# Slots of the last 256 tokens in buffers of their own, and another order of scatters, gathers and gate partials

## The chip, the cores and the metric

The kernel runs on one core of a Trainium2 chip. The time is device microseconds of one execution, from launch to end; the median of three runs of the kernel before is 1163.93 us (1163.17 to 1165.42). The engines are named as in the profile: PE (matmuls), PEld (its weight loads), DVE (vector), ACT (scalar), POOL (GpSimd, which also issues all indirect DMAs), SP (which issues the plain DMAs).

## The reference

Three parts follow each other: a cross attention between 512 tokens and 32 state rows for each of 8 x 8 heads, a gated network without routing, and a network of eight experts to which every token is routed by the largest gate logit. 4608 rows of 512 values go through the second and third part.

```
xread = softmax(x @ state.T / 8) @ state           # 8 x 8 heads, 512 rows of 64
sread = softmax(state @ x.T / 8) @ x               # 8 x 8 heads, 32 rows of 64
x = rows of [xread, sread]                         # 4608 x 512
x = (x @ w_a) * (x @ w_b) @ w_out                  # w_a, w_b: 512 x 1536
logits = x @ w_gate                                # 512 x 8
e_idx = argmax(logits); gate_w = softmax(logits)[e_idx]
eom = sigmoid(x @ w_output_gate)
for e in range(8):                                 # w1[e]: 512 x 1024, w2[e]: 1024 x 512
    mask = e_idx == e
    out[mask] = gate_w[mask] * eom[mask, e] * (relu(x[mask] @ w1[e]) @ w2[e])
```

## The kernel before

Every matmul of the two networks is done as three fp32r products (high times high, high times low, low times high; `three`, L1361 to L1365), so each operand has a high and a low half. ACT makes the high half, DVE or POOL the low half by a subtraction.

**First network, passes (b, f).** The rows go in nine batches: b = 0 to 7 are the 512 tokens of a batch, b = 8 the 256 rows of `sread`. For each batch there are 12 steps f. In step (b, f) PE computes two banks of 128 hidden columns (`stage_a` into PA and PB, 12 matmuls each when b = 8) and then, for the step before, the product with `w_out` (`stage_b`, 12 matmuls). Between them ACT copies PA, DVE multiplies (`g_sb`, L1203), ACT makes `ghi`, POOL `glo` (L605). The first half of a step needs the halves of its weights: `wlo_done` counts what POOL's `w_low` (L550 to L555) has made. The time of a step's parts is set by PE unless one of these waits.

**Steps laid between.** `steps(b, f)` puts small PE jobs into this stream, and the other engines follow the same list. For the gate logits of a batch, DVE splits its result into three bf16 parts, 128 columns c at a time (`y_parts`, L1037 to L1054, three DVE instructions), and PE multiplies them with the gates. For batch 7 this is done a quarter at a time in b = 8: job `LGP` number n (n = 0, 1, 2, matmuls L1427, x12) stands in the middle of `stage_b` of step `LG_PART[n]` = 4, 5, 7, and the fourth quarter in step 8. PE waits there for `yp_ready`. DVE's quarters c = 0 to 3 stand in its own stream in steps 3, 4, 6, 7 (`y_part`). In b = 8 POOL also issues the gathers of the first two blocks of the experts (`gather_early`), which DVE transposes in steps 6 and 9 (`turn_early`, L1142).

**Routing.** `route(b)` finds each token's expert, `placed(b)` (L1091 to L1125) its slot: a slot number `slot_i`, a value `rowx` for the table `slot_x` (which row of x to gather), and a pair `row2` for the table `slots` (which row of out to scatter to, and the scale). POOL scatters them with indirect DMAs, one for each 128 tokens: `scatter_x(b)` (L557 to L564) and `scatter_rows(b)` (L566 to L571). The three small buffers are the same for all batches, so `placed(b)` waits before it writes them until all earlier scatters have landed (L1104 to L1106). `placed(8)`, of two tiles, is the last; after it DVE computes how many blocks of 128 slots each expert has (`counts_ready`, L1282), and which table column belongs to which block (`columns`).

**Second network, blocks k.** A block is 128 slots of one expert. Blocks 0 to 3 belong to expert 0 and are known without the last batch: blocks 0 and 1 are the early ones, blocks 2 and 3 are gathered by `gather_known` (L630 to L637) into the one buffer `xg`; blocks from 4 on by `gather_x(q)` with k = q + 2 (L658 to L672), which reads the whole table `xid` and, for rows and scales, `meta`. SP loads these two from the tables in DRAM: `xid` when all `slot_x` scatters have landed (L526 to L529), `meta` when all `slots` scatters have (L530, L531). Each block is four gathers of 128 rows of 128 values, a transpose on DVE (`turn_x(k)`, L1167), `xs_hi` on ACT and `xs_lo` on DVE (L1302), then PE. After `counts_ready` ACT scales block 0 (`finish(0)`), and then makes `xs_hi` of block 2. POOL's order between the networks is written out at L651 to L656, and the loop over blocks at L681 to L683.

The stream of an engine is in order: what waits holds all behind it.

Of the kernel before, what the change touches and what calls it, by code (L numbers as in the profile page):

```python
# [48 lines left out]
TURN_EARLY = (6, 9)  # L49
LG_PART = (4, 5, 7)  # L50
LOW_LATE = {8: (10, 11)}
# [28 lines left out]
def build(nc, x_t, x_n, st_t, st_first, w_ab, w_o, gates, w1, w2, consts, ident_in, no_rows, no_x, out):  # L80
# [4 lines left out]
    with ctx:  # L85
# [113 lines left out]
        slot = sb("slot", [P, 4], F32)  # L199
        slot_i = sb("slot_i", [P, 4], I32)  # L200
        slot_q = sb("slot_q", [P, 4], I32)
# [11 lines left out]
        bcol = sb("block_column", [1, BLOCKS], I32)  # L213
        row2 = sb("row2", [P, 4, 2], F32)
        rowx = sb("rowx", [P, 4], F32)
        part = sb("part", [P, 4], I32)
# [324 lines left out]
        def _(pool):  # L541
# [15 lines left out]
            def scatter_x(b):  # L557
                if b == 0:
                    pool.wait_ge(slotx_clear, 16)
                pool.wait_ge(slots_ready, b + 1)  # L560
                pool.sem_inc(rows_seen, 1)
                for t in range(tiles_of(b)):
                    pool.indirect_dma_start(slot_x, bass.IndirectOffsetOnAxis(ap=slot_i[:, t:t + 1], axis=0),  # L563
                                            rowx[:, t:t + 1], None).then_inc(slotx_stored, 16)  # L564

            def scatter_rows(b):  # L566
                if b == 0:
                    pool.wait_ge(slots_clear, 16)
                for t in range(tiles_of(b)):
                    pool.indirect_dma_start(slots, bass.IndirectOffsetOnAxis(ap=slot_i[:, t:t + 1], axis=0),  # L570
                                            row2[:, t, :], None).then_inc(slots_stored, 16)  # L571

# [77 lines left out]

            gather_known(EARLY)  # L651
            scatter_rows(7)
            gather_known(EARLY + 1)
            scatter_x(8)
            scatter_y(1)
            scatter_rows(8)  # L656

            def gather_x(q):  # L658

                k = q + 2  # L660
                at_ = pool.value_load(bcol[0:1, bass.ds(column(k), 1)], min_val=0, max_val=E * COLS - 1)
                wait(pool, x_gathered, q * 64)
                pool.tensor_tensor(gcur[:, :].unsqueeze(2), xid[:, :, bass.ds(at_, 1)].bitcast(I32), part[:, :].unsqueeze(2),
                                   ALU.add).then_inc(gcur_set, 1)
                pool.tensor_copy(sidx[:, bass.ds(column(k), 1)], meta[:, bass.ds(at_, 1), 0].bitcast(I32))
                pool.tensor_copy(scales[:, bass.ds(column(k), 1)], meta[:, bass.ds(at_, 1), 1]).then_inc(meta_done, 1)
                pool.wait_ge(gcur_set, q)
                wait(pool, xr_done, k)
                pool.sem_inc(rows_seen, 1)
                for t in range(4):  # L670
                    pool.indirect_dma_start(xg[:, t * P:(t + 1) * P], None, x1, bass.IndirectOffsetOnAxis(  # L671
                        ap=gcur[:, t:t + 1], axis=0)).then_inc(x_gathered, 16)  # L672

            pool.wait_ge(y_stored, 36 * 16)
            pool.wait_ge(tables_ready, 1)
            pool.wait_ge(xid_loaded, 4 * 16)
            pool.wait_ge(meta_loaded, 16)
            pool.wait_ge(counts_ready, 1)
# [259 lines left out]
        def _(dve):  # L938
# [152 lines left out]
            def placed(b):  # L1091
# [11 lines left out]
                link(V.tensor_reduce(slot[:, 0:nt], tmp2[:, 0:nt, :], AX.X, ALU.add))  # L1103
                if b:  # L1104
                    dve.wait_ge(slots_stored, 64 * b)
                    dve.wait_ge(slotx_stored, 64 * b)  # L1106
# [618 lines left out]
```

## Time and profile before

| | |
|---|---|
| median of three runs | 1163.93 us |
| profiled execution, its own time | 1163.46 us |
| its span, first to last instruction | 1161.6 us |
| PE busy | 1129.1 us (97%) |
| DVE, ACT, POOL busy | 599.9, 430.7, 480.8 us |
| mean granted TensorE clock | 0.990 |
| PE busy from 50 to 680 us | 627.33 of 630 us |
| PE busy from 680 to 760 us | 68.06 of 80 us |
| PE busy from 760 to 1161 us | 388.77 of 401 us |

The first network ends at about 707 us, the experts' loop begins at about 731 us. Times in the rows are from the start of the span. A granted clock of 1.00 is TensorE's higher level (2.4 GHz), 0.50 its lower one (1.2 GHz). A matmul's duration in the rows includes its way through the array, and the next one begins earlier; how fast PE goes is read from the distance of two starts.

### The profile page before, as it was taken

To read this page: it belongs to the slowest core of one execution; us is meant where nothing else is said; L and a number is where in the kernel's file an instruction comes from. 1 tells how busy PE (TensorE), PEld (TensorE's weight loads), DVE (VectorE), ACT (ScalarE), POOL (GpSimd) and SP (SyncE) were. 2 spreads that over 40 slices of the span, in tenths; PEclk is the share of its full clock that TensorE was granted. 3 is DMA by queue.
4 is the path that set the end of the run, shared out by engine and by line. 5 is a ranking of instruction groups with operands and counts; after the bars stand their busy time and mean duration, and the time that the engine had idled before them with its cause. 6 is when DMAs were issued, how large, how long until landed. Compare 5 with 4: busy or idle time off the path is not lost.

```text
span 1161.6 us, 19503 instructions
## 1 busy us (share of the span) xinstructions
PE 1129.1 (97%) x7245; PEld 901.0 (78%) x7246; DVE 599.9 (52%) x1115; ACT 430.7 (37%) x803; POOL 480.8 (41%) x563
## 2 busy tenths in 40 slices
PE   8999999999999999999999999699999999999997
PEld 4777776777767777777777999499788788888887
DVE  3475756647558466575474476622643725216121
ACT  2444324324343343343343543412643634225221
POOL 1442214224142141242363676544545545455443
PEclk8999999999999999999999999999999999999999
DMA  7554423523534334223432345521551915111111
GB/s 268 187 186 159 126 95 110 167 90 109 148 112 130 125 109 146 92 93 110 145 109 92 104 151 178 173 80 50 177 183 61 319 38 187 45 45 47 43 46 39
DMA packets 62278, 141.54 MB, mean 122 GB/s; under 512 B 9248, under 2 KB 29600, under 8 KB 55136
## 3 DMA queue, kind: packets, MB, share of 16 engines
q1 hardware_dynamic: 51120, 118.22, 30.8%
q0 software_dynamic: 11088, 22.35, 6.1%
q8 instruction: 48, 0.79, 0.3%
q14 instruction: 22, 0.18, 0.1%
HBM read 122.67 MB, written 19.13 MB: 122 GB/s over the span
## 4 chain that ended last, share of the span: by engine, by line
PE 85%; POOL 4%; issue 3%; DMA 3%; DVE 3%; ACT 1%; POOLq 0%; DVEq 0%; SPq 0%; ACTq 0%
PE bank L1363 27%; PE bank L1365 25%; PE bank L1364 25%; PE bank L1394 5%; DMA xg<-x_rows,gather_cur 1%; DVE weights L1161 1%; POOL glo L605 1%; PE bank L1407 1%; PE bank L1427 1%; POOL slot_rows L570 1%; PE bank L1358 1%; POOL slot_x L563 1%; DMA slot_rows<-row,slot_i 1%; PE bank L1613 1%; DMA xt_in<-x_t 1%
## 5 line engine op out<-in xcount | busy, mean ns | idle before, releaser
L605 POOL TENSOR_TENSOR glo<-g_sb,ghi 128x512 fp32r<-128x512 f32 (+1 forms) x108 | 134.6, 1246 | 403.2 <-ACT ghi L691 402.7
L671 POOL DMA_INDIRECT xg<-x_rows,gather_cur x140 | 143.2, 1023 | 94.7 <-issue 87.8
L1363 PE MATMUL bank<-ghi,w_out 128*128 128x512 f32 (+1 forms) x432 | 173.4, 401 | 0.7 <-POOL glo L605 0.6
L1365 PE MATMUL bank<-ghi,w_out 128*128 128x512 f32 (+1 forms) x432 | 164.5, 381 | 0.0
L1364 PE MATMUL bank<-glo,w_out 128*128 128x512 f32 (+1 forms) x432 | 163.2, 378 | 0.0
L1363 PE MATMUL bank<-aT_hi,state_w 128*128 128x512 f32 x384 | 152.7, 398 | 1.0 <-DVE aT_lo L998 1.0
L1364 PE MATMUL bank<-aT_lo,state_w 128*128 128x512 f32 x384 | 149.6, 390 | 0.0
L1365 PE MATMUL bank<-aT_hi,state_w 128*128 128x512 f32 x384 | 149.6, 389 | 0.0
L1203 DVE TENSOR_TENSOR g_sb<-bank,a_sb 128x512 f32<-128x512 f32 (+1 forms) x108 | 70.9, 657 | 144.5 <-PE bank L1365 119.1
L691 ACT ACTIVATE a_sb<-bank 128x512 f32<-128x512 f32 (+1 forms) x108 | 61.9, 573 | 199.7 <-PE bank L1365 199.7
L1363 PEld LDWEIGHTS bank<-ghi,w_out 128*128 128x128 f32 x432 | 81.4, 188 | 57.6 <-issue 44.4
L1363 PE MATMUL bank<-xs_hi,weights 128*128 128x256 f32 x384 | 109.9, 286 | 10.9 <-DVE xs_lo L1302 10.9
L1363 PE MATMUL bank<-weights,ht_hi 128*128 128x512 f32 x296 | 118.0, 399 | 1.5 <-DVE ht_lo L1297 1.0
L1365 PE MATMUL bank<-weights,ht_lo 128*128 128x512 f32 x296 | 115.6, 390 | 0.0
L1364 PE MATMUL bank<-weights,ht_hi 128*128 128x512 f32 x296 | 115.5, 390 | 0.0
L1364 PE MATMUL bank<-xs_lo,weights 128*128 128x256 f32 x384 | 109.4, 285 | 0.0
L1365 PE MATMUL bank<-xs_hi,weights 128*128 128x256 f32 x384 | 109.4, 285 | 0.0
L1339 DVE SCALAR_TENSOR_TENSOR ht_lo<-bank,ht_hi 128x512 fp32r<-128x512 f32 x48 | 33.2, 692 | 138.8 <-ACT ht_hi L926 138.8
L691 ACT ACTIVATE ghi<-g_sb 128x512 fp32r<-128x512 f32 (+1 forms) x108 | 66.0, 611 | 97.1 <-DVE g_sb L1203 97.1
L1365 PEld LDWEIGHTS bank<-ghi,w_out 128*128 128x128 f32 x432 | 81.5, 189 | 16.7
L1364 PEld LDWEIGHTS bank<-glo,w_out 128*128 128x128 f32 x432 | 81.7, 189 | 13.0
L1363 PEld LDWEIGHTS bank<-aT_hi,state_w 128*128 128x128 f32 x384 | 72.1, 188 | 19.1 <-issue 1.7
(197 smaller groups left out, 2133.0 us busy)
## 6 DMA issues: line engine op xcount, KB each, us to landing
w_ring<-w_ab SPq DMA_DIRECT2D x48, 1024.0 KB, 4.9
raw<-w SPq DMA_DIRECT2D x30, 1024.0 KB, 6.1
xn_in<-x_n SPq DMA_DIRECT2D x16, 512.0 KB, 3.5
x_rows<-y_sb SPq DMA_DIRECT2D x32, 256.0 KB
xt_in<-x_t SPq DMA_DIRECT2D x7, 1024.0 KB, 5.2
w_raw<-w_ab SPq DMA_DIRECT2D x8, 512.0 KB, 6.0
w_out_raw<-w_o POOLq DMA_DIRECT2D x12, 256.0 KB, 4.9
xg<-x_rows,gather_cur POOLq DMA_INDIRECT x140
```

The costliest lines, as they stand in the source:

```text
L563: pool.indirect_dma_start(slot_x, bass.IndirectOffsetOnAxis(ap=slot_i[:, t:t + 1], axis=0), rowx[:, t:t + 1], None).then_inc(slotx_stored, 16)
L570: pool.indirect_dma_start(slots, bass.IndirectOffsetOnAxis(ap=slot_i[:, t:t + 1], axis=0), row2[:, t, :], None).then_inc(slots_stored, 16)
L605: pool.tensor_tensor(glo[:, f % 2, 0:cols], g_sb[:, 0:cols], ghi[:, f % 2, 0:cols].bitcast(F32), ALU.subtract).then_inc(g_split, 1)
L671: pool.indirect_dma_start(xg[:, t * P:(t + 1) * P], None, x1, bass.IndirectOffsetOnAxis(ap=gcur[:, t:t + 1], axis=0)).then_inc(x_gathered, 16)
L691: return nc.scalar.activation(dst, src, ACT.Copy)
L1161: V.tensor_tensor(W[:, a + HALF:a + HALF + PIECE], raw[:, n, :], W[:, a:a + PIECE].bitcast(F32), ALU.subtract).then_inc(w2_split[n // 4], 1)
L1203: V.tensor_tensor(g_sb[:, 0:cols], PB[:, 0:cols], a_sb[:, 0:cols], ALU.mult).then_inc(g_done, 1)
L1339: V.scalar_tensor_tensor(out=ht_lo[:, 2 * q:2 * q + 2, :, :].rearrange("p j b t -> p (j b t)"), in0=PS[2 + q % 2][:, :], scalar=0.0, in1=h ...
L1363: T.matmul(acc, hi_s, hi_m, start=start, stop=False)
L1364: T.matmul(acc, hi_s, lo_m, start=False, stop=False)
L1365: return T.matmul(acc, lo_s, hi_m, start=False, stop=stop)
L1394: last = T.matmul(banks[q][j * NS:(j + 1) * NS, :], st_in[rows, b % 2, j, :], moving[rows, j, :], start=True, stop=True)
```

## The change

Four things are changed.

1. `LG_PART` is (5, 6, 7) instead of (4, 5, 7): the gate jobs of quarters 0 and 1 of batch 7 stand one step later in PE's stream. DVE's and ACT's streams stay as they are.
2. `slot_i`, `row2` and `rowx` exist twice; the second set is used by batch 8 alone, and `placed(8)` doesn't wait for scatters.
3. `scatter_x(8)` stands ahead of `gather_known(3)` in POOL's stream instead of behind it.
4. In `gather_x` the four gathers stand ahead of the copies to `sidx` and `scales`, and the wait for `meta` stands ahead of these copies instead of ahead of the loop.

```
-LG_PART = (4, 5, 7)
+LG_PART = (5, 6, 7)
...
-        slot_i = sb("slot_i", [P, 4], I32)
+        slots_i = [sb("slot_i", [P, 4], I32), sb("slot_i_last", [P, 2], I32)]
...
-        row2 = sb("row2", [P, 4, 2], F32)
-        rowx = sb("rowx", [P, 4], F32)
+        rows2 = [sb("row2", [P, 4, 2], F32), sb("row2_last", [P, 2, 2], F32)]
+        rowsx = [sb("rowx", [P, 4], F32), sb("rowx_last", [P, 2], F32)]
...
 # scatter_x(b), scatter_rows(b): slots_i[b // 8], rowsx[b // 8], rows2[b // 8] in place of the one set
...
             gather_known(EARLY)
             scatter_rows(7)
+            scatter_x(8)
             gather_known(EARLY + 1)
-            scatter_x(8)
             scatter_y(1)
             scatter_rows(8)
...
                                    ALU.add).then_inc(gcur_set, 1)
-                pool.tensor_copy(sidx[:, bass.ds(column(k), 1)], meta[:, bass.ds(at_, 1), 0].bitcast(I32))
-                pool.tensor_copy(scales[:, bass.ds(column(k), 1)], meta[:, bass.ds(at_, 1), 1]).then_inc(meta_done, 1)
                 pool.wait_ge(gcur_set, q)
                 wait(pool, xr_done, k)
                 pool.sem_inc(rows_seen, 1)
                 for t in range(4):
                     pool.indirect_dma_start(xg[:, t * P:(t + 1) * P], None, x1, bass.IndirectOffsetOnAxis(
                         ap=gcur[:, t:t + 1], axis=0)).then_inc(x_gathered, 16)
+                pool.wait_ge(meta_loaded, 16)
+                pool.tensor_copy(sidx[:, bass.ds(column(k), 1)], meta[:, bass.ds(at_, 1), 0].bitcast(I32))
+                pool.tensor_copy(scales[:, bass.ds(column(k), 1)], meta[:, bass.ds(at_, 1), 1]).then_inc(meta_done, 1)
...
             pool.wait_ge(xid_loaded, 4 * 16)
-            pool.wait_ge(meta_loaded, 16)
...
+                slot_i, row2, rowx = slots_i[b // 8], rows2[b // 8], rowsx[b // 8]
-                if b:
+                if 0 < b < 8:
                     dve.wait_ge(slots_stored, 64 * b)
                     dve.wait_ge(slotx_stored, 64 * b)
```

PE's stream in the middle of `stage_b` for step (8, 3), before (a row is line, operation, written tile <- read tiles, shape; `wg_115` and `y1p` are the gates and the bf16 parts of batch 7):

```order
L1364 MATMUL bank<-glo,w_out 128x256
L1365 MATMUL bank<-ghi,w_out 128x256
L1427 MATMUL bank<-wg_115,y1p 128x48 x12
L1363 MATMUL bank<-ghi,w_out 128x256
L1364 MATMUL bank<-glo,w_out 128x256
```

The same place of the changed kernel, whose lines are one further on:

```order
L1365 MATMUL bank<-glo,w_out 128x256
L1366 MATMUL bank<-ghi,w_out 128x256
L1364 MATMUL bank<-ghi,w_out 128x256
L1365 MATMUL bank<-glo,w_out 128x256
L1366 MATMUL bank<-ghi,w_out 128x256
```

The twelve gate matmuls of quarter 0 are gone from here; they now stand in the next `stage_b`, where those of quarter 1 stood, and those of quarter 1 in the one after it, which had none.

POOL's stream between the two networks, from the scatters of batch 7's rows to the first gather of the loop, before (the names in brackets are the semaphores that a row waits for):

```order
L570 DMA slot_rows<-row_150,slot_i 38912x2 x4
L636 DMA xg<-x_rows,gather_early 128x128 [waits xr_done,x_gathered,b_done]
L636 DMA xg<-x_rows,gather_early 128x128 x3
L563 DMA slot_x<-rowx,slot_i 38912x1 [waits slots_ready]
L563 DMA slot_x<-rowx,slot_i 38912x1
L679 TENSOR_LOAD block_counts [waits meta_loaded,xid_loaded,counts_ready,tables_ready,y_stored]
L663 TENSOR_TENSOR gather_cur<-x_rows,part 128x4
L665 COPY scatter_rows<-meta 128x1
L666 COPY scales<-meta 128x1
L671 DMA xg<-x_rows,gather_cur 128x128 [waits gcur_set,xr_done]
```

The same rows of the changed kernel:

```order
L570 DMA slot_rows<-row_151,slot_i 38912x2 x4
L563 DMA slot_x<-rowx_last,slot_i_last 38912x1 [waits slots_ready]
L563 DMA slot_x<-rowx_last,slot_i_last 38912x1
L636 DMA xg<-x_rows,gather_early 128x128 [waits xr_done,x_gathered,b_done]
L636 DMA xg<-x_rows,gather_early 128x128 x3
L679 TENSOR_LOAD block_counts [waits xid_loaded,counts_ready,tables_ready,y_stored]
L663 TENSOR_TENSOR gather_cur<-x_rows,part 128x4
L669 DMA xg<-x_rows,gather_cur 128x128 [waits gcur_set,xr_done]
L669 DMA xg<-x_rows,gather_cur 128x128 x3
L672 ISA [waits meta_loaded]
```

Block 3's four gathers now stand behind the wait for the last slots, and the wait for `meta` behind block 4's gathers. Left out in both pieces are `scatter_y(1)` and the two scatters of `scatter_rows(8)`, which stand ahead of L679 as before.

## Rows read from the trace of the kernel before

**Rows 1.** PE's longest group of waits, whole span; columns: waited for, us in total, times, longest us.

```profile
PE bank L1363 <- DVE xs_lo L1302: 13.4, 6, 7.6
```

**Rows 2.** Timeline of PE: start us, us, instruction, [idle before <- releaser].

```profile
674.25 0.64 PE L1427 MATMUL bank<-wg,y1p 128*128 128x48 bf16 x12 [2.06 <-DVE y1p L1054]
...
685.85 0.28 PE L1363 MATMUL bank<-x_hi,w_hi 128*128 128x256 f32 x1
...
731.66 0.50 PE L1363 MATMUL bank<-weights,xs_hi 128*128 128x512 f32 x1 [2.45 <-DVE xs_lo L1302]
...
744.90 0.50 PE L1363 MATMUL bank<-weights,ht_hi 128*128 128x512 f32 x1 [0.72 <-DVE ht_lo L1297]
...
755.60 0.55 PE L1363 MATMUL bank<-xs_hi,weights 128*128 128x256 f32 x1 [7.65 <-DVE xs_lo L1302]
```

**Rows 3.** Stretches: us, busy us of PE, PEld, DVE, ACT, POOL; granted clock, DMA share, GB/s.

```profile
674.70:677.60 2.90, 2.90 (x18) 2.90 (x16) 0.89 (x1) 1.75 (x4) 2.88 (x4) 0.50 0.97 366
...
731.60:735.90 4.30, 4.24 (x12) 3.30 (x12) 2.91 (x10) 2.40 (x5) 2.98 (x3) 0.60 0.70 206
...
740.00:748.00 8.00, 6.87 (x30) 4.67 (x28) 4.84 (x9) 5.28 (x11) 5.02 (x6) 1.00 0.97 366
```

**Rows 4.** DMA issues from 673 to 674 us: count, median us from issue to landing.

```profile
xg_early<-x_rows,gather_early POOLq DMA_INDIRECT x1, 6.5
```

**Rows 5.** Timeline of DVE in the last pass of the first network.

```profile
666.92 2.56 DVE L1045 TENSOR_TENSOR y1r<-yT,y1p 128x512 f32<-128x512 f32 x1
...
669.98 4.12 DVE L1054 TENSOR_TENSOR y1p<-y1r,y1p 128x512 bf16<-128x512 f32 x1
...
680.24 0.70 DVE L1142 STREAM_TRANSPOSE xr_early<-xg_early 128x512 f32<-128x512 f32 x1
...
682.43 1.66 DVE L1054 TENSOR_TENSOR y1p<-y1r,y1p 128x512 bf16<-128x512 f32 x1
...
686.72 0.69 DVE L1054 TENSOR_TENSOR y1p<-y1r,y1p 128x512 bf16<-128x512 f32 x1
```

**Rows 6.** Timeline of POOL in the same stretch.

```profile
666.39 2.53 POOL L554 TENSOR_TENSOR w_lo<-w_raw,w_hi 128x512 fp32r<-128x512 f32 x2
...
671.03 2.52 POOL L554 TENSOR_TENSOR w_lo<-w_raw,w_hi 128x512 fp32r<-128x512 f32 x2
...
675.67 2.52 POOL L554 TENSOR_TENSOR w_lo<-w_raw,w_hi 128x512 fp32r<-128x512 f32 x2
```

**Rows 7.** Timeline of DVE from the last ranks to block 4.

```profile
725.61 0.17 DVE L1111 CAST rowx<-cst 128x2 int32<-128x2 f32 x1 [4.98 <-DMA slot_rows<-row,slot_i]
...
733.81 0.69 DVE L1167 STREAM_TRANSPOSE xr<-xg 128x512 f32<-128x512 f32 x1
...
744.16 0.68 DVE L1297 TENSOR_TENSOR ht_lo<-bank,ht_hi 128x512 fp32r<-128x512 f32 x1
...
751.57 0.71 DVE L1167 STREAM_TRANSPOSE xr<-xg 128x512 f32<-128x512 f32 x1 [6.73 <-DMA xg<-x_rows,gather_cur]
```

**Rows 8.** Timeline of POOL from the last scatters to block 4's gather.

```profile
721.87 0.98 POOL L636 DMA_INDIRECT xg<-x_rows,gather_early  x1 [0.30 <-issue]
...
727.93 1.01 POOL L563 DMA_INDIRECT slot_x<-rowx,slot_i  x1 [1.27 <-DVE row L1125]
...
741.78 2.52 POOL L663 TENSOR_TENSOR gather_cur<-x_rows,part 128x4 int32<-128x4 int32 x1 [6.58 <-issue]
...
745.14 1.00 POOL L671 DMA_INDIRECT xg<-x_rows,gather_cur  x1 [0.59 <-issue]
```

**Rows 9.** Chain of waits, the same stretch: start us, us, what.

```profile
720.60 4.93 DMA slot_rows<-row,slot_i
...
739.97 0.51 POOLq L679
...
748.95 2.53 DMA xg<-x_rows,gather_cur
```

More of the change, by code:

```diff
@@ L49 @@
 TURN_EARLY = (6, 9)
-LG_PART = (4, 5, 7)
+LG_PART = (5, 6, 7)
 LOW_LATE = {8: (10, 11)}
@@ L562, in scatter_x @@
                 for t in range(tiles_of(b)):
-                    pool.indirect_dma_start(slot_x, bass.IndirectOffsetOnAxis(ap=slot_i[:, t:t + 1], axis=0),
-                                            rowx[:, t:t + 1], None).then_inc(slotx_stored, 16)
+                    pool.indirect_dma_start(slot_x, bass.IndirectOffsetOnAxis(ap=slots_i[b // 8][:, t:t + 1], axis=0),
+                                            rowsx[b // 8][:, t:t + 1], None).then_inc(slotx_stored, 16)
             def scatter_rows(b):
@@ L569, in scatter_rows @@
                 for t in range(tiles_of(b)):
-                    pool.indirect_dma_start(slots, bass.IndirectOffsetOnAxis(ap=slot_i[:, t:t + 1], axis=0),
-                                            row2[:, t, :], None).then_inc(slots_stored, 16)
+                    pool.indirect_dma_start(slots, bass.IndirectOffsetOnAxis(ap=slots_i[b // 8][:, t:t + 1], axis=0),
+                                            rows2[b // 8][:, t, :], None).then_inc(slots_stored, 16)
             def early_rows():
@@ L652, in _ @@
             scatter_rows(7)
+            scatter_x(8)
             gather_known(EARLY + 1)
-            scatter_x(8)
             scatter_y(1)
@@ L664, in gather_x @@
                                    ALU.add).then_inc(gcur_set, 1)
-                pool.tensor_copy(sidx[:, bass.ds(column(k), 1)], meta[:, bass.ds(at_, 1), 0].bitcast(I32))
-                pool.tensor_copy(scales[:, bass.ds(column(k), 1)], meta[:, bass.ds(at_, 1), 1]).then_inc(meta_done, 1)
                 pool.wait_ge(gcur_set, q)
@@ L672, in gather_x @@
                         ap=gcur[:, t:t + 1], axis=0)).then_inc(x_gathered, 16)
+                pool.wait_ge(meta_loaded, 16)
+                pool.tensor_copy(sidx[:, bass.ds(column(k), 1)], meta[:, bass.ds(at_, 1), 0].bitcast(I32))
+                pool.tensor_copy(scales[:, bass.ds(column(k), 1)], meta[:, bass.ds(at_, 1), 1]).then_inc(meta_done, 1)
             pool.wait_ge(y_stored, 36 * 16)
@@ L1103, in placed @@
                 link(V.tensor_reduce(slot[:, 0:nt], tmp2[:, 0:nt, :], AX.X, ALU.add))
-                if b:
+                slot_i, row2, rowx = slots_i[b // 8], rows2[b // 8], rowsx[b // 8]
+                if 0 < b < 8:
                     dve.wait_ge(slots_stored, 64 * b)
```

7 lines of the change are left out of this document (3 added, 4 removed).

## The prediction, made before the changed kernel had run

> **What bounds the kernel now.** I read the table of busy times first: PE is busy 97% of the span, but only 68.06 of the 80 us from 680 to 760, between the two networks. So the change is worth what it gives back to PE there. Next the waits of PE: the largest group is on `xs_lo`, 13.4 us in six waits, the longest 7.6 us [rows 1]. The timeline of PE puts the places in order [rows 2]: 2.06 us before the gate matmuls of quarter 1 at 674.25, 2.45 us before block 2 at 731.66, 7.65 us before block 4 at 755.60. The sum is 12.2 us idle. An idle PE also loses afterwards: from 674.70 to 677.60 the granted clock was 0.50, the lower level, so half of 2.9 us, 1.45 us, is lost; from 731.60 to 735.90 it was 0.60 [rows 3]. After the wait of 0.72 us at 744.90 it stayed at 1.00 (the stretch from 740 to 748). Last the chain of waits with the timelines of DVE and POOL, to see what ends each wait.
>
> I count times on the trace's own axis. S is by how much PE comes earlier out of the first network; all later times are then S earlier, and I leave S out until the sum.
>
> **Part 1, the gate jobs one step later.** The wait at 674.25 is for `y1p`, which DVE ended at 669.98 + 4.12 = 674.10 [rows 5]. With job 1 a step later PE runs on: the last six matmuls of the `stage_b`, 0.72 us at 0.12 from start to start (the pace of these matmuls at full clock), from 672.0 to 672.8. Then step (8, 6) needs the low halves of `w_low(7)`, which POOL ends at 671.03 + 2.52 = 673.55 [rows 6]. So a wait of 0.9 us takes the place of the 2.06, short enough by the 0.72 us above to leave the clock alone. From 673.65: 24 matmuls 2.88, a `stage_b` with its gate job 1.75 (1.44 and 0.31), 24 matmuls 2.88, half a `stage_b` 0.72: PE is at job 2 at 681.9. Before, it came there at about 684.7.
>
> Job 2 needs quarter 2, and that does not come earlier. In DVE's stream it stands behind `turn_early(0)`, and this waits for the gather issued at 673.71, which took 6.5 us to land [rows 4], at 680.2; DVE began at 680.24 [rows 5] though it shows no idle time there. SP had issued the loads ahead of it before the removed wait. So quarter 2 begins at 680.9 as before. Before, it ended at 682.43 + 1.66 = 684.09, with POOL's work on `w_low` beside it. Now POOL is earlier: `w_low(8)` ends at 675.67 + 2.54 = 678.2 [rows 6], then glo 0.75 and `w_low(9)` 2.53, to 681.5. While POOL did such a pair at 666.39, DVE's first instruction of a quarter took 2.56 us and ended 0.56 after it [rows 5, 6]; so here it ends at 682.05, and two more of at most 0.69, as the one at 686.72 [rows 5], end at 683.4. PE waits from 681.9 to 683.6, 1.7 us, ends the `stage_b` in 1.03 and begins step (8, 8) at 684.6 instead of 685.85 [rows 2]: 1.2 us earlier. If the clock falls in this wait as at 674.7, 1.45 us of that go. It fell after 2.06 and not after 0.72; 1.7 lies between. If the quarter ends at 684.09 as before and the clock falls, S is (685.85 − 684.24 − 1.03) − 1.45 = −0.85. I take S = 0.5, the middle of 1.2 with and without the fall; ends −0.85 and 1.2. Job 0 a step later meets data that are there since 665.5, and costs nothing.
>
> **Part 2, buffers of their own.** DVE stood 4.98 us at 725.61 until the scatter issued at 720.60 had landed, 4.93 us later [rows 7, 9]. That wait goes whole, since the slots of batch 8 are ready 4.98 us before. All that follows on DVE and ACT moves by it: block 2's `xs_lo` would let PE start at 731.66 − 4.98 = 726.7, and PE is done with the early blocks only at 729.2. So this wait of PE (2.45 us) and its slow stretch, 0.4 of 4.3 = 1.7 us, are gone. What is late next: DVE's own chain. From `turn_x(3)` at 733.81 to the end of block 2's second `ht_lo` at 744.84, 11.03 us, DVE is nearly all busy with expert 1's weights, and PE waits for that `ht_lo` [rows 2, 7]: it ended at 744.16 + 0.68. So a gain at block 2 is kept only as far as `turn_x(3)` comes earlier.
>
> **Part 3, scatter ahead of gather.** The slots are ready at 722.15, and POOL, free at 721.87 [rows 8], keeps its distance of 0.8 us: scatters 722.95 to 725.25, instead of 727.93. Block 3's four gathers, 1.28 us apart, stood at 721.87 and now start at 725.5; the last starts at 729.4. To landing the trace has 2.53 us on a free queue, 4.93 and 6.5 behind loads [rows 4, 9]; the load of `xid` now runs beside. So `turn_x(3)` is at 731.9 to 735.9, and I take 733, 3.6 us after the last issue, between the first two. `ht_lo` then ends at 744.0 instead of 744.84. The gain of part 2 is for the most part handed to this wait: PE will idle before block 3's `down` instead of before block 2. POOL ends the four gathers at 730.35, where `scatter_y(1)` finds its data, and the last two scatters end at 735.2 as before. `xid` lands 5 us earlier, at about 731.
>
> **Part 4, gathers ahead of the copies and of meta.** Before, POOL was idle from 735.2 (741.78 − 6.58) to 739.97 for `meta`, and needed 1.81 us more for the loads of registers before the index addition at 741.78 [rows 8, 9]. Now it begins at 735.4 and is there at 737.2. The addition took 2.52 us instead of its usual 0.21, while DVE ran its subtractions on weights; the gathers began 0.84 us after its end, 0.3 of it for the two copies. Now it falls into the six subtractions that follow `turn_x(3)`, to 738.6. So the first gather starts at 738.0 (free) to 739.5, late end 740.3; I take 738.8, against 745.14. The last starts 3.8 later, at 742.6. Its landing was 2.53 us before [rows 9], when the loads of weights ended at about 749. Now it stands among them: the DMA engines are 97% busy from 740 to 748 [rows 3], and behind such loads it was 4.93 and 6.5. I take 4.9: landed at 747.5. Ends: 741.8 + 2.53 = 744.3 and 744.1 + 6.5 = 750.6. From `turn_x(4)` at 751.57 to PE at 755.60 are 4.03 us [rows 2, 7]. Block 4 starts at 751.5 instead of 755.60: 4.1 us earlier, ends 1.0 and 7.2. PE's wait there stays about as long as 4 us, and so does the slow stretch behind it.
>
> The Trainium skill has a price for the landing ("DMA: Bandwidth & Descriptors", section "Anatomy of one DMA — SWDGE (gpsimd) path"): 2.0 us and the bytes at 436 GB/s, for these 64 KB an estimate of 2.15 us. The 2.53 us of rows 9 agree, the 6.5 us of rows 4 do not. By that rule the landing hides nothing of the gain, and the time would be that of the first rival below.
>
> It also speaks against the moved addition ("SBUF — State Buffer", section "Who interferes with whom"): a DVE instruction with two SBUF inputs and a GpSimd instruction that reads SBUF exclude each other, and the second waits until the first finishes. By that the addition would lose one subtraction of some 0.6 us; here it lost 2.3 us over four of them, so the row asks more than the rule. The sum would be 0.4 us better by the rule.
>
> In the later blocks the copies stood 0.3 us ahead of the gathers. PE's remaining waits on `xs_lo` are 3.3 us in four; I take nothing, at most 1.2 us. The rows and scales that now come later are for a block two ahead of the one being scaled.
>
> **The sum.** 0.5 + 4.1 = 4.6 us. The profiled execution took 1163.46 us, so 1158.9; the median of the runs is 0.47 above it: 1159.3 us. Ends of the terms: 1.2 + 7.2 = 8.4 us, and −0.85 + 1.0 = 0.15 us.
>
> **Rivals.** First, the gathers land as on a free queue, at 744.3 or soon after, and the clock holds at job 2: 8.4 us, 1155.5. For it: the 2.53 us; before, too, the first of the four were issued under 97% load. Against it: 6.5 us, measured where a gather stood behind loads just issued.
>
> Second, the gain is eaten: the gathers land only with the weights and the clock falls at job 2. Then 0.2 to 2 us, about 1162.7. For it: rows 4.
>
> Third, slower: quarter 2 becomes what the removed wait was. If POOL's subtractions get ahead of DVE's last instruction too, it takes 4.12 us as at 669.98 instead of 0.69, quarter 2 ends 3.4 us after my late end, and S is −0.85 − 3.4 = −4.25. With block 4 at 1.7 earlier the kernel is 2.5 us slower, 1166.5. It decides from the point where −S is larger than the gain before block 4. Against it: POOL has only `w_low(9)` left and then must itself wait for DVE's `g_sb`. The other way to a loss, block 3's late gather, sets in where `turn_x(3)` + 11.03 + 4.03 passes 755.60 + 0.5, that is, at 741.0; my late end is 735.9.
>
> That the change does not act is no case: the wait of 4.98 us needs the shared buffer.
>
> **How the numbers follow.** Forecast 0.52 (1157.5 to 1161.3 by itself), first rival 0.25, second 0.15, third 0.08. A difference of 0.2%, 2.3 us, is about what a measurement of this kernel tells from none. Faster: 0.52 + 0.25 + 0.06 of the second = 0.83; same: the rest of the second and a little of the third, 0.10; slower 0.07. The range goes from 1154.8, the first rival with 0.7 us in the later blocks, to 1162.3.
>
> **What would show it.** DVE has no wait at L1111's place; PE no wait before block 2, but one of 2 to 4 us before block 3's `down`; a wait of about 1 us before step (8, 6) on `w_lo` and one of 1 to 2 us at job 2 on `y1p`; the first L669 gather 6 us earlier against the scatter of the last rows, landing 4 to 5 us after its last issue; PE's wait before block 4 about 4 us. I am wrong if that wait is gone, if `turn_early(0)` begins well before 680, or if the time from 760 on changes by more than 1 us.

## The result, and the profile after

Times are medians in us; n is the number of runs.

| | us | lowest to highest | n |
|---|---|---|---|
| before | 1164.98 | 1163.17 to 1165.71 | 9 |
| changed | 1161.11 | 1156.44 to 1162.77 | 9 |
| ratio | 0.9959 | [0.9947, 0.997] | |

The changed kernel is faster by 4.8 us by the ratio (3.5 to 6.2 by its interval), 3.9 between the medians. The forecast was 1159.3, with a range of 1154.8 to 1162.3. The measured time is 1.8 us above the forecast, and 1.05 of that is the kernel before, whose median rose from 1163.93 to 1164.98 with six more runs. The profiled execution of the changed kernel is the slowest of its nine: 1162.77 us, with a span of 1160.9. The trace therefore shows a gain of only 0.7 us against the profiled execution of before (1163.46), and its parts must be read with care.

The first care is the axis. The first `g_sb` of the span, ahead of everything that was changed, stands later in the changed kernel. The rows are of DVE; first before, then changed (start us, us, instruction, idle before):

```profile
24.64 0.69 DVE L1203 TENSOR_TENSOR g_sb<-bank,a_sb 128x512 f32<-128x512 f32 x1 [2.53 <-PE bank L1365]
```

```profile
26.47 0.69 DVE L1204 TENSOR_TENSOR g_sb<-bank,a_sb 128x512 f32<-128x512 f32 x1 [4.10 <-PE bank L1366]
```

The stretch from 20 to 30 us says why. The last three columns are the granted clock, the DMA share and GB/s; before, then changed:

```profile
20.00:30.00 10.00, 9.02 (x64) 5.51 (x63) 3.96 (x6) 5.12 (x10) 4.39 (x5) 1.00 0.39 136
```

```profile
20.00:30.00 10.00, 9.03 (x47) 6.28 (x46) 3.51 (x6) 4.65 (x9) 2.54 (x3) 0.83 0.23 75
```

PE was busy for the same 9.0 us, at a clock of 0.83 instead of 1.00, and got through 47 matmuls instead of 64. Of the gap of 1.84 us, 0.26 was there when the first matmul of this product started (21.57 and 21.83); the other 1.58 came while the clock was low, from 22 to 26 us. The gap stands unchanged up to 668 us (`glo` starts at 665.71 in the one and 667.55 in the other). So 1.84 is subtracted from a time of the changed kernel to compare it with the rows of before. Where I compare with a time in the prediction, which left S out, I subtract 0.38, which is 1.84 less the measured S of 1.46 (below).

PE's waits in the changed kernel answer to [rows 1] (waited for: us in total, times, longest us):

```profile
PE bank L1364 <- DVE xs_lo L1303: 9.0, 5, 6.0
PE bank L1364 <- DVE ht_lo L1298: 4.2, 2, 3.8
...
PE bank L1428 <- DVE y1p L1054: 1.1, 1, 1.1
```

The wait on `xs_lo` went from 13.4 to 9.0 us and a wait on `ht_lo` of 3.8 is new. The timeline of PE gives the places, in the order of [rows 2]:

```profile
675.53 0.36 PE L1364 MATMUL bank<-x_hi,w_hi 128*128 128x256 f32 x1 [0.47 <-POOL w_lo L554]
...
685.14 0.46 PE L1428 MATMUL bank<-wg,y1p 128*128 128x48 bf16 x12 [1.07 <-DVE y1p L1054]
...
686.23 0.28 PE L1364 MATMUL bank<-x_hi,w_hi 128*128 128x256 f32 x1
...
740.10 0.76 PE L1364 MATMUL bank<-weights,ht_hi 128*128 128x512 f32 x1 [3.81 <-DVE ht_lo L1298]
...
754.99 0.55 PE L1364 MATMUL bank<-xs_hi,weights 128*128 128x256 f32 x1 [5.98 <-DVE xs_lo L1303]
```

Three stretches of the changed kernel, in the columns of [rows 3]:

```profile
685.00:688.00 3.00, 2.86 (x33) 2.89 (x34) 2.93 (x5) 2.11 (x5) 1.71 (x2) 1.00 0.03 5
740.10:743.00 2.90, 2.90 (x8) 2.21 (x8) 2.90 (x6) 0.00 (x0) 2.59 (x2) 0.50 0.92 331
740.00:748.00 8.00, 7.90 (x25) 6.37 (x26) 4.85 (x8) 2.67 (x5) 6.52 (x7) 0.63 0.98 353
```

Behind the wait of 1.07 us at 685.14 the granted clock stayed at 1.00. Behind the wait of 3.81 us it was 0.50, the lower level.

Part 1: the first step after quarter 2 starts at 686.23, on before's axis at 684.39 instead of 685.85. S is 1.46 us. DVE's side of quarter 2 and its work from the last slots on (answers to [rows 5] and [rows 7]):

```profile
681.46 0.71 DVE L1143 STREAM_TRANSPOSE xr_early<-xg_early 128x512 f32<-128x512 f32 x1 [2.36 <-DMA xg_early<-x_rows,gather_early]
682.10 1.71 DVE L1045 TENSOR_TENSOR y1r<-yT,y1p 128x512 f32<-128x512 f32 x1
...
684.30 0.69 DVE L1054 TENSOR_TENSOR y1p<-y1r,y1p 128x512 bf16<-128x512 f32 x1
...
721.77 0.17 DVE L1112 CAST rowx_last<-cst 128x2 int32<-128x2 f32 x1
...
733.39 0.71 DVE L1168 STREAM_TRANSPOSE xr<-xg 128x512 f32<-128x512 f32 x1 [3.32 <-DMA xg<-x_rows,gather_early]
735.65 3.70 DVE L1131 TENSOR_TENSOR weights<-raw,weights 128x512 fp32r<-128x512 f32 x6 [1.55 <-ACT weights L691]
739.27 0.68 DVE L1298 TENSOR_TENSOR ht_lo<-bank,ht_hi 128x512 fp32r<-128x512 f32 x1
739.87 1.28 DVE L1131 TENSOR_TENSOR weights<-raw,weights 128x512 fp32r<-128x512 f32 x2
741.07 2.49 DVE L1162 TENSOR_TENSOR weights<-raw,weights 128x512 fp32r<-128x512 f32 x4
743.48 0.68 DVE L1303 TENSOR_TENSOR xs_lo<-xr,xs_hi 128x512 fp32r<-128x512 f32 x1
...
751.00 0.71 DVE L1168 STREAM_TRANSPOSE xr<-xg 128x512 f32<-128x512 f32 x1 [5.80 <-DMA xg<-x_rows,gather_cur]
```

The wait of 4.98 us at `rowx` is gone. POOL's timeline holds the surprise (answers to [rows 8]):

```profile
724.01 0.97 POOL L563 DMA_INDIRECT slot_x<-rowx_last,slot_i_last  x1 [2.20 <-DVE row_last L1126]
...
726.55 0.98 POOL L636 DMA_INDIRECT xg<-x_rows,gather_early  x1 [0.30 <-ACT y_sb L884]
...
730.40 0.95 POOL L636 DMA_INDIRECT xg<-x_rows,gather_early  x1 [0.30 <-issue]
...
736.03 0.35 POOL L663 TENSOR_TENSOR gather_cur<-x_rows,part 128x4 int32<-128x4 int32 x1
737.22 1.17 POOL L669 DMA_INDIRECT xg<-x_rows,gather_cur  x1 [0.84 <-POOL gather_cur L663]
738.70 1.48 POOL L669 DMA_INDIRECT xg<-x_rows,gather_cur  x1 [0.30 <-issue]
740.49 4.49 POOL L669 DMA_INDIRECT xg<-x_rows,gather_cur  x1 [0.31 <-issue]
745.28 0.94 POOL L669 DMA_INDIRECT xg<-x_rows,gather_cur  x1 [0.30 <-issue]
```

The third of block 4's gathers took 4.49 us to issue where the fourth took 0.94. The chain of waits has all of it on the path, with the landing behind it (the answer to [rows 9]):

```profile
740.49 4.49 POOL xg L669
744.98 0.30 issue
745.28 5.63 DMA xg<-x_rows,gather_cur
```

SP issued three loads of weights (1 MB each) beside these gathers, two from 738.32 on and one at 743.58.

### The profile page after: what moved, and what is told of

Read it like the earlier page. It is cut to its first block, busy times and chain, and to the rows that moved or that the text cites. A ratio compares the mean times of both kernels' runs of the same rounds, so it can differ in the third digit from the quotient of the medians.

```text
span 1160.9 us, 19502 instructions
## 1 busy us (share of the span) xinstructions
PE 1130.3 (97%) x7245; PEld 902.2 (78%) x7246; DVE 598.9 (52%) x1115; ACT 430.3 (37%) x803; POOL 482.5 (42%) x563
## 4 chain that ended last, share of the span: by engine, by line
PE 85%; POOL 4%; DVE 3%; issue 3%; DMA 2%; ACT 1%; DVEq 0%; POOLq 0%; SPq 0%; ACTq 0%
PE bank L1364 27%; PE bank L1366 25%; PE bank L1365 25%; PE bank L1395 5%; DVE weights L1162 1%; DMA xg_early<-x_rows,gather_early 1%; PE bank L1408 1%; POOL glo L605 1%; PE bank L1428 1%; PE bank L1614 1%; PE bank L1359 1%; POOL slot_x L563 1%; DMA xt_in<-x_t 1%; POOL xg L669 1%; POOL xg L636 1%
## 5 line engine op out<-in xcount | busy, mean ns | idle before, releaser
L669 POOL DMA_INDIRECT xg<-x_rows,gather_cur x140 | 146.4, 1046 | 107.3 <-DVE xr L1168 63.2
```

## The experiments

Each kernel was run beside the kernel before on the same chip. "Block 4" below is PE's start of block 4 less the first `g_sb` of the same trace, which takes the start's jitter out: 730.96 before (755.60 − 24.64), 728.52 changed. From block 4 to the last instruction all fourteen traces take 405.1 to 406.6 us, so the kernels differ in what lies ahead of it.

| label | us | lowest to highest (n) | before | ratio and interval | block 4 |
|---|---|---|---|---|---|
| e1_gate_jobs_only | 1162.52 | 1161.87 to 1163.87 (11) | 1165.07 | 0.998 [0.9971, 0.9989] | 729.17 |
| e2_without_gate_jobs | 1160.1 | 1158.91 to 1164.13 (6) | 1165.07 | 0.9958 [0.9946, 0.997] | 730.78 |
| e3_gather_first | 1161.48 | 1158.92 to 1162.41 (5) | 1165.07 | 0.9964 [0.9951, 0.9977] | 727.64 |
| e4_copies_first | 1161.61 | 1160.98 to 1162.96 (6) | 1165.07 | 0.9969 [0.9957, 0.998] | 728.09 |
| e5_loads_held | 1155.99 | 1154.62 to 1158.54 (5) | 1164.58 | 0.9925 [0.9911, 0.9938] | 724.98 |
| e6_quarter_first | 1159.57 | 1158.41 to 1161.59 (5) | 1164.58 | 0.9961 [0.9947, 0.9975] | 726.30 |
| e7_gather_first_loads_held | 1158.14 | 1157.21 to 1158.24 (5) | 1164.58 | 0.9944 [0.993, 0.9957] | 724.14 |
| e8_transpose_behind_weights | 1157.96 | 1157.36 to 1158.21 (5) | 1164.58 | 0.9942 [0.9928, 0.9955] | 724.93 |
| e9_all_three | 1154.14 | 1152.4 to 1154.31 (5) | 1164.45 | 0.9905 [0.9891, 0.9918] | 720.49 |
| e10_changed_again | 1160.23 | 1158.83 to 1161.62 (6) | 1164.45 | 0.9962 [0.9949, 0.9975] | 727.28 |
| e11_no_subtractions_beside | 1160.9 | 1160.36 to 1162.14 (7) | 1164.45 | 0.9969 [0.9958, 0.998] | 727.19 |
| e12_before_loads_held | 1164.78 | 1163.83 to 1166.08 (10) | 1164.45 | 1.0003 [0.9994, 1.0012] | 730.77 |

**Gate jobs alone.** The kernel before with

```
-LG_PART = (4, 5, 7)
+LG_PART = (5, 6, 7)
```

> The kernel before with the gate jobs at (5, 6, 7) and nothing else. Theory (the parts add up, each removes its own wait): PE comes 1.4 us earlier to step (8, 8), as in the changed kernel's trace (685.85 against 686.25 - 1.84 of start), and since the whole chain to block 4 hangs on the end of the first network, the time is 1.4 us lower (1.2 to 3). Rival (the chain through the tables is bound by landings that do not move): the 1.4 us are absorbed in the wait before block 2 or 4 and the time is within 0.5 us of before.

The first expectation came in. The interval puts the gain at 1.3 to 3.4 us, 2.3 by the ratio. The waits are those of the changed kernel: 0.5 on `w_lo`, 1.1 on `y1p`. Block 4 is 1.8 us earlier. So the single change is worth more than the 0.5 that the prediction gave it, and all of it reaches the end.

**Changed without the gate jobs.** The same line turned back in the changed kernel.

> The changed kernel with the gate jobs back at (4, 5, 7). Theory (parts add up): 1.4 us (1.2 to 3) slower than the changed kernel, so 2.5 us faster than before; the wait of 2.06 us on y1p with its slow stretch is back. Rival: as the changed kernel.

The ratio is that of the changed kernel. The runs of this kernel spread over 5 us, and the profiled one (1164.13) is its slowest, with block 4 hardly earlier than before; its third gather took 4.49 us too. By the medians the gate jobs give 2.3 us alone and nothing on top of the rest; but the two ratios are each uncertain by some 1.3 us, so it is not shown that the 1.4 us are missing. What the gate jobs give is not lost at the held gather either: less the first `g_sb`, the third gather ends 1.7 us later here than in the changed kernel (745.51 − 25.26 against 744.98 − 26.47).

**Block 3's gather first.** The changed kernel with part 3 turned back:

```
-            scatter_x(8)
             gather_known(EARLY + 1)
+            scatter_x(8)
```

> The changed kernel with block 3's gather ahead of the scatter of the last slots, as before the change. Theory (block 3's late gather takes back what the own buffers give): the transpose of block 3 begins as soon as DVE is free, near 730 instead of 733.4, the wait of 3.8 us on ht_lo before block 3's down shrinks below 1 us, and xid lands at about 735 instead of 731, still ahead of the last scatter's end at 735; so block 4's gather starts no later and the time is 0 to 3 us lower than the changed kernel's. Rival (the scatter first is what lets block 4 start early): block 4's gather starts 3 us later and the time is 2 us higher.

Neither expectation came in: the time is that of the changed kernel. The wait before block 3's `down` is gone (0.3 us), `turn_x(3)` is at 728.63, and the wait before block 4 grows to 10.5 us. POOL now idles 3.85 us, most of it for `xid`, and its four gathers meet an idle DVE and take 0.94 to 0.98 each:

```profile
737.18 1.99 POOL L663 TENSOR_TENSOR gather_cur<-x_rows,part 128x4 int32<-128x4 int32 x1 [3.85 <-issue]
740.01 0.98 POOL L669 DMA_INDIRECT xg<-x_rows,gather_cur  x1 [0.84 <-POOL gather_cur L663]
741.29 0.96 POOL L669 DMA_INDIRECT xg<-x_rows,gather_cur  x1 [0.30 <-issue]
```

Less the first `g_sb`, the first gather starts 3.6 us later than in the changed kernel, and yet the four end 0.6 us earlier (744.76 − 25.63 against 746.22 − 26.47). Part 3 buys 3.6 us at the first gather and pays them back at the held gathers. This was the first sign that the hold belongs to DVE.

**Part 4 turned back.** In the changed kernel the copies and the wait for `meta` stand ahead of the gathers again, as in the first lines of the diff's last two pieces.

> The changed kernel with the copies and the wait for meta back ahead of the gathers. Theory (part 4 is what starts block 4's gather earlier, but its landing does not follow in full): first gather at about 742 to 745 instead of 737.2, all four of 0.95 us since DVE's burst is over, block 4 at most 1 to 2.5 us later than in the changed kernel. Rival (the wait for meta carries the whole gain): block 4 starts 5 us later and nothing is left of the gain but the 1.4 us of the gate jobs.

The addition starts at 740.43 and takes 2.41 us, the gathers start at 743.67 and take 0.94 to 0.99 each. Block 4 is 0.4 us earlier than in the changed kernel's first trace and 0.8 later than in its second (e10). The ratios give part 4 about 1 us, which their intervals don't tell from nothing. Less the first `g_sb`, it brings the first gather 7.0 us forward, into the run of subtractions that holds the third, so that the last gather comes only 2.8 us forward; and from its start to `turn_x(4)` it is 5.72 us with part 4 and 2.52 without, which takes these 2.8 back.

**Loads of weights held.** One wait on SP, ahead of the loop that loads the weights of expert 2 and on, lets them start only when block 4's rows have landed:

```
+            sp.wait_ge(x_gathered, 3 * 64)
             with sp.Fori(2, E) as e:
```

> The changed kernel, but SP loads expert 2's weights only when block 4's gather has landed. Theory (the gather's landing stands behind these 3 MB): the last of the four gathers lands about 2.5 us after its issue instead of 5.7, PE's wait before block 4 shrinks by 3 us or more, the time is 3 us lower than the changed kernel's; expert 2's weights are not needed before some 800 us, so nothing is given back. Rival (the landing hangs on POOL: the third gather is held 4.5 us by DVE's subtractions whatever the loads do): the third gather still takes 4.5 us and the time is lower by less than 1 us.

1155.99: 4.0 us faster than the changed kernel by the ratios, 4 to 5 by the medians. The third and the last gather of block 4, the transpose that waits for it, and PE's start of block 4:

```profile
739.27 4.50 POOL L670 DMA_INDIRECT xg<-x_rows,gather_cur  x1 [0.30 <-issue]
744.07 0.94 POOL L670 DMA_INDIRECT xg<-x_rows,gather_cur  x1 [0.30 <-issue]
```

```profile
746.71 0.71 DVE L1169 STREAM_TRANSPOSE xr<-xg 128x512 f32<-128x512 f32 x1 [2.89 <-DMA xg<-x_rows,gather_cur]
```

```profile
750.70 0.55 PE L1365 MATMUL bank<-xs_hi,weights 128*128 128x256 f32 x1 [3.77 <-DVE xs_lo L1304]
```

From the start of the last gather to the transpose it is 2.64 us instead of 5.72. The third gather still takes 4.50: the hold does not come from the loads. The loads start at 746.95 instead of 738.32 (9.4 us later, less the first `g_sb`), which costs nothing that the medians show.

**Quarter 2 first.** In DVE's stream of step (8, f) the changed kernel's `turn_early` stands behind the parts of the quarter instead of ahead:

```
-                    if b == 8 and f in TURN_EARLY:
-                        turn_early(TURN_EARLY.index(f))
                     for c in y_part(b, f):
                         y_parts(b - 1, c)
+                    if b == 8 and f in TURN_EARLY:
+                        turn_early(TURN_EARLY.index(f))
```

> The changed kernel with DVE's quarter 2 ahead of the transpose of early block 0 in step (8, 6). Theory (PE's wait of 1.1 us at gate job 2 comes from the landing of that gather, issued at the same point of POOL's stream): quarter 2 is done before PE comes, the wait is gone and the time is 1 us lower than the changed kernel's. Rival (the stretch after it is bound by POOL and the second early gather): the wait is gone but the time stays.

PE's wait of 1.1 us at job 2 is gone, as the profile of before said it would be (the quarter waited for the transpose's data). The ratio is that of the changed kernel; a gain of 1 us can't be told, so the runs don't decide between the two expectations.

**Block 3's gather first and loads held.** The edits of e3 and e5 together.

> The changed kernel with block 3's gather ahead of the last scatter, and the loads of expert 2 held as in the run before last. Theory (landing behind loads): gathers of block 4 at about 740 to 744 of 0.95 us, since DVE is idle then, landed by 747; PE's wait before block 4, 10.5 us in the variant without held loads, shrinks to 7, and the time is 2.5 us below that variant, at about 1159. Rival: the landing comes 5 us after the last issue also without loads, and the time stays.

1158.14, 2.3 us below e3 by the ratios, as the first expectation had it. It is 2.2 us slower than e5 by the medians, though its block 4 is 0.8 earlier in the one trace. The gathers run at 0.95 and land 2.66 us after the last start; but POOL idles 4.01 us, most of it for `xid`.

**Transpose behind the weights.** DVE transposes block 3's rows only after the six `w1_lo` that stood behind it:

```
                     w1_lo(n, par, e)
+                if not prev:
+                    turn_x(EARLY + 1)
                 ht(0, k)
...
-            turn_x(EARLY + 1)
             experts(dve, expert)
```

> The changed kernel with DVE's transpose of block 3 behind the first six subtractions of expert 1's weights instead of ahead of them. Theory (these six wait for nothing but stand behind a transpose that waits 3.3 us for its gather): the six run from about 730 to 734, the transpose follows at once, the wait of 3.8 us on ht_lo and the slow stretch behind it are gone; the index addition of block 4 no longer meets them, and the time is 2 us lower than the changed kernel's, or, if block 4's wait takes all of it, the same with that wait 3 to 5 us longer. Rival: the gathers start later because the transpose ends later than 734.1, and the time is higher.

1157.96, 2 to 3 us faster than the changed kernel. DVE fills its wait for block 3's rows with the six subtractions; PE's wait for `ht_lo` falls from 3.8 to 0.6 us. And DVE is through its run when the third gather starts:

```profile
737.44 1.49 POOL L669 DMA_INDIRECT xg<-x_rows,gather_cur  x1 [0.30 <-issue]
739.23 0.95 POOL L669 DMA_INDIRECT xg<-x_rows,gather_cur  x1 [0.30 <-DMA meta<-slot_rows]
```

The second gather stood beside the four `w2_lo`:

```profile
736.21 2.48 DVE L1162 TENSOR_TENSOR weights<-raw,weights 128x512 fp32r<-128x512 f32 x4
```

The rows land 6.13 us after the start of the last gather, behind the loads. This kernel takes the hold of the third gather away and keeps the late landing; e5 does the reverse; each gives a part. How much of e8's gain is the hold and how much PE's wait for `ht_lo` no run separates.

**All three.** The edits of e5, e6 and e8 in the changed kernel.

> The changed kernel with the loads of expert 2 held until block 4's gather has landed, the transpose of block 3 behind six of expert 1's subtractions, and quarter 2 ahead of the transpose of early block 0. Theory (three separate waits): gathers of block 4 of 0.95 to 1.5 us each from about 735, the last at 740, landed 3 us after it; PE's wait before block 4 falls from 7.6 to 4.5 us and the one at gate job 2 is gone; about 1154, 10 to 11 us below the kernel before. Rival (what remains is one chain that all three shorten): no better than the best single one, 1156.

1154.14: 10.3 us below before between the medians, 0.9905 [0.9891, 0.9918], and the best of all. POOL, DVE and PE:

```profile
738.33 0.94 POOL L670 DMA_INDIRECT xg<-x_rows,gather_cur  x1 [0.30 <-issue]
739.58 0.95 POOL L670 DMA_INDIRECT xg<-x_rows,gather_cur  x1 [0.30 <-issue]
```

```profile
742.16 0.71 DVE L1169 STREAM_TRANSPOSE xr<-xg 128x512 f32<-128x512 f32 x1 [3.17 <-DMA xg<-x_rows,gather_cur]
```

```profile
746.17 0.55 PE L1366 MATMUL bank<-xs_hi,weights 128*128 128x256 f32 x1 [4.11 <-DVE xs_lo L1304]
```

Neither the long hold nor the late landing is left (2.58 us). Block 4 is 10.5 us earlier than before by the traces, and the time follows it.

**The changed kernel again.** No edit.

> The changed kernel once more, on the same chip as the run above. Its nine times lie in two groups, 1156.4 to 1159.3 and 1161.1 to 1162.8. Theory: the third gather of block 4 is held 4.5 us by DVE in one group and not in the other, so a trace of a time under 1160 shows gathers of at most 1.5 us. Rival: the groups come from the clock's return in the first 30 us, 1.8 us between the profiled executions, and the trace shows the 4.5 us whatever its time.

1160.23 in six more runs. Its third gather took 4.49 us as well (at 739.02), in a run of 1160.03. Block 4 is 3.7 us earlier than before where the first trace had 2.4. So the first trace gives 1.2 us less than the second. The hold is there in both, and in e6 in a run of 1158.91; so nothing supports that it sets the slower runs apart. The fastest runs of the changed kernel (1156.4 to 1158.4) have no trace, and for them this stays open.

**No subtractions beside the gather.** For expert 1 the first four `w2_lo` stand behind `turn_x(4)`:

```
-                for n in w2[:W2_EARLY]:
+                held = w2[:W2_EARLY] if not prev else ()
+                for n in w2[:W2_EARLY] if prev else ():
                     w2_lo(n, par, e)
                 xs(k + 1)
                 ht(1, k)
                 turn_x(k + 2)
+                for n in held:
+                    w2_lo(n, par, e)
```

> The changed kernel with DVE's first four subtractions of expert 1's w2 moved behind the transpose of block 4, so that they don't run while POOL issues block 4's gathers. Theory (POOL's third gather of 4.5 us is held by DVE's uninterrupted subtractions): it takes 0.95 to 1.5 us, all four are issued by 742.5 instead of 746.2; but DVE then has eight subtractions between transpose and xs_lo, 2.5 us more, so the time stays within 2 us of the changed kernel's. Rival (POOL waits for room behind the loads of weights): the third gather still takes 4.5 us.

The third gather's issue falls from 4.49 to 2.08 us, by 2.41; the four moved subtractions take 2.49. POOL, then DVE:

```profile
739.85 2.08 POOL L669 DMA_INDIRECT xg<-x_rows,gather_cur  x1 [0.30 <-issue]
742.24 0.95 POOL L669 DMA_INDIRECT xg<-x_rows,gather_cur  x1 [0.30 <-issue]
```

```profile
739.23 1.28 DVE L1131 TENSOR_TENSOR weights<-raw,weights 128x512 fp32r<-128x512 f32 x2
740.42 0.69 DVE L1303 TENSOR_TENSOR xs_lo<-xr,xs_hi 128x512 fp32r<-128x512 f32 x1
```

The subtractions now stand between `turn_x(4)` and `xs_lo` (eight in a row, 4.90 us, instead of four), so the 2.4 are paid back there. There is no gain in time, but the length of the hold follows the length of the run.

**The kernel before with its loads held.** The wait of e5 in the kernel before.

> The kernel before with expert 2's loads held until block 4's gather has landed. Theory (in the kernel before the gathers are issued when the loads are nearly through, so there is little to win): the last gather, issued at 748.95, lands after 2.5 us as before, and the time is within 1 us of before. Rival (the loads delay the tables or the gathers there too): 2 us or more faster.

1.0003 [0.9994, 1.0012]: nothing. There the last gather starts when the loads are nearly done. From its start to the transpose it is 2.61 us with the loads held and 2.62 without (751.57 − 748.95 [rows 7, 9]). The late landing is a cost that the change brought in.

## Why the prediction was right, point by point

**What bounds it.** Right. The whole gain lies between the networks. From block 4 to the last instruction it is 406.0 us before (1161.6 − 755.60) and 405.9 changed.

**Part 1, S.** Mechanism right, size off: 1.46 us against the 0.5 taken, and past the late end of 1.2. The wait for `w_low(7)` was 0.47 instead of 0.9. The quarter waited for the early gather, as forecast; DVE began `turn_early(0)` at 679.62 on before's axis (681.46 − 1.84; forecast 680.2), and the quarter ended at 683.15 (684.30 + 0.69 − 1.84) against 683.4. PE came to job 2 at 682.23 on this axis, 0.3 later than forecast. So the wait at job 2 was 1.07 and not 1.7, and behind 1.07 the clock held at 1.00. Most of the error is the halving of the term for a possible fall of the clock: without it the forecast had 1.2.

**Part 2.** Right: DVE's wait of 4.98 gone, PE's wait before block 2 gone, and a new wait of 3.81 us before block 3's `down`, forecast at 2 to 4. In e10 that wait was 2.92.

**Part 3.** Right, and in the first trace to the tenth: `turn_x(3)` at 733.39, in the prediction's frame 733.01, forecast 733. In e10 it is 732.2 in the same frame, so the tenth is luck. Its chain of 11.03 us to the second `ht_lo` measured 11.81 (745.20 − 733.39), in two parts: DVE waited 1.55 us for ACT's half of the weights, where 1.22 stood before, and 0.35 for ACT's `ht_hi` ahead of the second `ht_lo`.

**Part 4.** This step failed in its sizes: 4.1 us forecast, 1.0 in the profiled execution, the low end of the term (2.2 in e10). In the prediction's frame:

| | forecast | measured |
|---|---|---|
| index addition starts | 737.2 | 735.65 |
| first gather starts | 738.8 | 736.84 |
| last gather starts | 742.6 | 744.90 |
| landed, `turn_x(4)` | 747.5 | 750.62 |
| block 4 | 751.5 | 754.61 |

The start was 2.0 us better than forecast. The addition took 0.35 us and not 2.52 or the 1.4 supposed: it stood beside the first of the six subtractions (735.65 to 736.34) and ended with it at 736.38; and the loads of registers, put in series at 1.81 us, ran beside the scatters on POOL's sequencer. Then the four gathers, forecast at 3.8 us from the first start to the last, took 8.06: the first two 0.22 and 0.53 too long, the third 3.54. −1.96 + 0.22 + 0.53 + 3.54 is the 2.3 us by which the last starts late. The landing, forecast at 4.9, took 5.72, 0.8 more: together 3.1 us. The prediction had a price for a held addition and none for a held issue, though both are POOL's work beside the same instructions.

In the profiled execution the sum is so 1.46 + 1.0 = 2.5 us and the start's 1.84 stand against it: 0.6 left, the 0.7 measured. In e10 the same sum is 1.45 + 2.2 = 3.7 us. Over all runs the change gives 3.9 to 4.8 us. That the forecast's 4.6 lies among these is in part luck: S was taken 1.0 too small and part 4 too large, by 3.1 in the one trace and 1.9 in the other, and even the sum of e10 leaves out 0.2 to 1.1 us of the measured gain. Where these come from is open; the trace of before has the earliest start of all fourteen, and its 1163.46 us lie 1.5 below the median of its kernel.

Of the signs given, these did not come: PE's wait before block 4 is 5.98 us and not about 4, since the rows came 3.1 us later than forecast; the landing took 5.72 and not 4 to 5; the first gather of the loop stands 8.7 us earlier against the scatter of the last rows, and not 6. The sign of being wrong at `turn_early(0)`, a start well before 680, came near with 679.62.

The runs of the changed kernel spread over 6.3 us, where before spreads over 2.5 beside it, and this was not foreseen. Over 20 runs of before it is 4.7, and over six of the changed kernel (e10) 2.8, so the difference is less clear than it looks. The start's jitter (first `g_sb` from 24.64 to 26.58 over all traces) explains at most 1.9 of it. What the rest is stays open: no trace of a run without the hold was to be had.

**The rivals.** The first (landing on a free queue) is refuted for the changed kernel by 5.72 us, and its landing is what comes with the loads held: 2.64 us in e5. That e5's 1156.0 is near the rival's 1155.5 proves nothing: e5 has the hold of 4.50 us, which the rival did not have. The second (gain eaten, 1162.7) is what the profiled execution alone looks like, in part by another mechanism: beside the late landing (3.1 us more than in e5) it is the issue of the third gather, 3.54 us too long, and the clock held at job 2. The third (quarter 2 slower) is refuted: its last part took 0.69.

**What holds the third gather.** Two ways stood against each other: the loads' traffic, or DVE. With no loads (DMA share 0.06 from 740 to 746 in e5) the third gather's issue is 4.50; with DVE idle, beside loads (e3) or not (e7), all four take 0.94 to 0.98; with four subtractions less it is 2.08. So it is DVE. The end fits closely: in six traces (changed, e2, e5, e6, e10, e11) the third gather ended 0.81 to 0.83 us after the end of `xs_lo`, the last of an unbroken run of subtractions with both inputs in SBUF (changed: 744.98 and 744.16; e11: 741.93 and 741.11), which is the issue's own 0.95 less a first 0.13. `ht_lo`, which reads one input from PSUM, followed at once in e6 and held nothing. The first two gathers were held as well, to the end of the instruction then running: the second ended 0.83 us after the sixth `w1_lo` (740.18 and 739.35). The long index addition of before fits the same picture. It ended at 744.30 (741.78 + 2.52), 0.07 us after the end of `xs_lo`:

```profile
743.55 0.68 DVE L1302 TENSOR_TENSOR xs_lo<-xr,xs_hi 128x512 fp32r<-128x512 f32 x1
```

In e1, e3, e4, e7 and e12 the additions of 1.82 to 3.02 us ended 0.05 to 0.07 us after `xs_lo` as well. But a run does not always hold to its end: in e8 the gather issued at 737.44 beside the four `w2_lo` ended at 738.92, 0.84 us after the end of the third of them (738.09), while the fourth still stood ahead of `xs_lo`. Why the third gather is held over the whole rest of the run, and others over one instruction, is open.

The Trainium skill's rule ("SBUF — State Buffer", section "Who interferes with whom"), that one who comes second waits until the first instruction finishes, fits the first two gathers, 0.22 and 0.53 us, and not the third, nor the addition of before at 2.52 us. The same section of the Trainium skill infers that a DVE `tensor_tensor` leaves descriptor generation alone; here it does not, with 4.49 us against 0.94.

The Trainium skill's price for the landing ("DMA: Bandwidth & Descriptors", section "Anatomy of one DMA — SWDGE (gpsimd) path"), by my estimate 2.15 us, is 0.4 to 0.5 us below the 2.58 to 2.66 from the last start to the transpose in the four kernels where no loads are under way, and far from the 5.1 to 6.2 where they had just been issued.

## What to carry to other kernels

When a transfer's issue is moved earlier, list what runs on the other engines and queues in its new place, and price the issue itself and the landing there, not where it stood: here the new place cost 3.5 us at the issue of the third gather and 3 at the landing. Here the waits that were taken away uncovered others that were hidden behind them; taking these away too (e9) more than doubled the gain, though e5 and e8 each gave only part. And before terms are read from two traces, align them on an event ahead of the change: 1.84 of the first microseconds were no effect at all.

## What the runs showed of the hardware

- GpSimd's issue of an indirect gather of 128 rows takes 0.94 to 0.98 us beside an idle VectorE, and up to 4.50 us beside a run of VectorE subtractions with both inputs in SBUF; with four subtractions (2.49 us) taken out of the run the issue was 2.41 us shorter (e11). It does not always wait for the end of the run: 1.49 us beside four such subtractions in e8.
- Four such gathers land 2.6 us after the start of the last when no weight loads are under way (e5, e7, e9, e12), and 5.1 to 6.2 us after it behind 1 MB loads that another queue had just issued (changed, e2, e3, e6, e8, e10, e11). Where the loads were nearly through it was 2.5 to 2.6 us too (before, e1, e4).
- The granted clock held at 1.00 after 1.07 us without work on PE and was 0.50 after 3.81 us; before, it held after 0.72 and fell after 2.06.
- From 20 to 30 us the granted clock differed between two executions (1.00 and 0.83). All that follows stood 1.84 us later in the second, 1.58 of them gained while its clock was low.
